# VectorE's attention events at other steps, and scores beside the chunk ahead from chunk 6 instead of chunk 4

## What was changed

`BESIDE_FROM` goes from 4 to 6. For chunks before that, the transposes stand at 0.75 of the interval (before: 0.19) and wait for the same chunk's finished score matrix; the own sums stand at 0.25 (0.38) and their placing at 0.38 (0.5). The scan that makes `prod` becomes an event of its own, `growth`, at 0.8 of the interval ahead (0.6 from chunk 6 on), while `queries` keeps only the product. Among events of one step, VectorE does `result_lo` ahead of `state`. ScalarE's copy of the cross scores waits for the state as well, and the scores' waits are written anew.

```diff
--- before.py
+++ after.py
@@ -54,7 +54,7 @@
 
 FIRST_SIZES = (1, 2, 3, 3, 3, 4, 4, 4)
 RAW_TILES = 1
-BESIDE_FROM = 4
+BESIDE_FROM = 6
 
 
 class EnginePrograms:
@@ -106,7 +106,7 @@
 
 
 def transpose_step(c):
-    return between(c, 0.75 if beside(c) else 0.19)
+    return between(c, 0.75)
 
 
 def cross_step(c):
@@ -114,11 +114,15 @@
 
 
 def place_step(c):
-    return FINISH[c - 1] + 2 if beside(c) else between(c, 0.5)
+    return FINISH[c - 1] + 2 if beside(c) else between(c, 0.38)
 
 
 def same_step(c):
     return FINISH[c - 1] + 2 if beside(c) else between(c, 0.65)
+
+
+def growth_step(c):
+    return between(c - 1, 0.6 if beside(c) else 0.8)
 
 
 def queries_step(c):
@@ -667,6 +671,7 @@
                     wait(act, aa_done, c + 1)
                     wait(act, y_done, c)
                     wait(act, x_lo_done, c - raw_chunks)
+                    wait(act, state_ready, kept(c))
                     nc.scalar.activation(blocks(a_sb, WHOLE, a_cross_at(0, 0), (NT, 2), (1, 2 * HC)),
                                          blocks(att_ps, WHOLE, cross_at(0, 0), (cross_at(1, 0) - cross_at(0, 0), 2), (1, 2 * HC)),
                                          ACT.Copy).then_inc(cross_done, 1)
@@ -794,7 +799,7 @@
                     wait(dve, prod_done, c)
                     nc.vector.reciprocal(seed[:, :, 0:1], after[:, :, 0:1]).then_inc(seed_done, 1)
 
-                def queries(c):
+                def growth(c):
 
                     b = c % 2
                     wait(dve, seed_done, c + 1)
@@ -803,6 +808,10 @@
                                                  part_w(b).rearrange("p j c -> p (j c)"),
                                                  seed[:, :, :].rearrange("p j c -> p (j c)"),
                                                  0.0, ALU.mult, ALU.add).then_inc(prod_done, 1)
+
+                def queries(c):
+
+                    b = c % 2
                     wait(dve, prod_done, c + 1)
                     wait_inputs(dve, c)
                     wait(dve, y_done, c - 1)
@@ -929,24 +938,27 @@
                     dve.wait_ge(w_summed, 1)
                     nc.vector.tensor_copy(w_flag[:, :], x_ps[0][0:1, 0:1]).then_inc(flag_set, 1)
 
-                due = by_step(("state", lambda c: FINISH[c] + 1, [c for c in range(1, CHUNKS) if keeps(c)]),
-                              ("result_lo", lambda c: FINISH[c] + 1, range(raw_chunks, CHUNKS)),
-                              ("own", lambda c: FINISH[c - 1] + 1 if beside(c) else between(c, 0.38), range(1, CHUNKS)),
+                due = by_step(("result_lo", lambda c: FINISH[c] + 1, range(raw_chunks, CHUNKS)),
+                              ("state", lambda c: FINISH[c] + 1, [c for c in range(1, CHUNKS) if keeps(c)]),
+                              ("own", lambda c: FINISH[c - 1] + 1 if beside(c) else between(c, 0.25), range(1, CHUNKS)),
                               ("suffix", lambda c: between(c - 1, 0.38), range(2, CHUNKS)),
                               ("place_own", place_step, range(1, CHUNKS)),
                               ("same", same_step, range(1, CHUNKS)),
+                              ("growth", growth_step, range(2, CHUNKS)),
                               ("queries", queries_step, range(2, CHUNKS)))
 
                 if chunked:
                     nc.vector.memset(minus_one[:, :], -1.0).then_inc(biases, 1)
                     nc.vector.memset(one_half[:, :], 0.5).then_inc(biases, 1)
                     suffixes(0)
+                    growth(0)
                     queries(0)
                     own_sums(0)
                     place_own(0)
                     same_scores(0)
                     suffixes(1)
                     next_state(0)
+                    growth(1)
                     queries(1)
                 else:
                     split_x_lo(FIRST)
@@ -971,6 +983,8 @@
                                     place_own(c)
                                 elif stage == "same":
                                     same_scores(c)
+                                elif stage == "growth":
+                                    growth(c)
                                 elif stage == "queries":
                                     queries(c)
                         if f > 0 and not t.raw:
@@ -1000,7 +1014,7 @@
                     if c > 0:
                         wait_result(pe, c - 1)
                     wait(pe, state_ready, kept(c))
-                    wait(pe, a_ready, c + 1 if beside(c) else c)
+                    wait(pe, a_ready, c + 1 if c > 0 else 0)
                     for j in range(NJ):
                         last = nc.tensor.transpose(tk_part(c, j), k_dec[c % 2][:, j * C:(j + 1) * C], ident[:, 0:P])
                     last.then_inc(tk_done, 1)
@@ -1010,12 +1024,8 @@
                     wait(pe, r_dec_done, c + 1)
                     wait(pe, k_dec_done, 2 * (c + 1))
                     wait(pe, a_ready, c)
-                    if beside(c):
-                        wait_result(pe, c - 2)
-                        wait(pe, k_nat_ready, kept(c))
-                    elif c > 0:
-                        wait_result(pe, c - 1)
-                        wait(pe, k_nat_ready, kept(c + 1))
+                    wait(pe, k_nat_ready, kept(c))
+                    wait_result(pe, c - 2 if beside(c) else c - 1)
                     for n in range(2):
                         for j in IN_TURN:
                             for hh, rows in enumerate(HEADS):
```

## What the kernel has to compute

```python
# attention: B, H, S, D = 4, 8, 768, 48
for t in range(S):
    cur = np.einsum('bhd,bhe->bhde', u[None] * kt, vt)
    y[:, :, t] = np.einsum('bhd,bhde->bhe', rt, state + cur)
    state = wt[:, :, :, None] * state + np.einsum('bhd,bhe->bhde', kt, vt)
# two MLPs on 3072 tokens, 384 -> 2048 -> 384
x = y.transpose(0, 2, 1, 3).reshape(B * S, H * D)
h = x @ w_in
x = np.where(h >= 1, h, np.where(h <= -1, 0.0, (h + 1) ** 2 / 4)) @ w_out
h = x @ w2_in
out = (h / (1 + np.exp(-1.702 * h))) @ w2_out
```

## Baseline

| | before |
|---|---|
| time, median of 3 runs | 919.23 us (918.8 to 920.97) |
| the profiled execution: its time, its span | 921.78 us, 920.0 us |
| TensorE busy | 892.4 us, 97% |
| VectorE busy | 481.7 us, 52% |
| ScalarE busy | 428.1 us, 47% |
| GpSimd busy | 142.2 us, 15% |
| TensorE busy from 0 to 20, 20 to 40, 40 to 60 us | 14.5, 16.2, 16.9 us |
| TensorE busy from 60 to 80, 80 to 100, 100 to 120 us | 15.9, 17.5, 18.8 us |
| TensorE busy from 460 to 900 us | 440.0 us |
| VectorE busy from 40 to 60 us | 16.1 us |

### Its profile

One profiled execution on the slowest core, in us unless ns is written; L12 is line 12 of the kernel. 1 busy time (PEld: TensorE's weight loads), 2 busy tenths in 40 slices (PEclk: granted clock), 3 DMA queues, 4 the chain that ended last, 5 costly groups with the idle time before them and its releaser, 6 DMA issues.

```text
span 920.0 us, 16043 instructions
## 1 busy us (share of the span) xinstructions
PE 892.4 (97%) x6232; PEld 768.0 (83%) x6232; DVE 481.7 (52%) x702; ACT 428.1 (47%) x820; POOL 142.2 (15%) x124
## 2 busy tenths in 40 slices
PE   7887999999999999999999999999999999999997
PEld 4777899999999888888888888888888888888886
DVE  5767756566677656664346553343343343333332
ACT  4655665555655545554466642332332332332322
POOL 4534411123224222330002200000000000000000
PEclk9989999999999999999999999999999999999999
DMA  9633223142331332210043320100200200200001
GB/s 356 231 102 108 69 87 101 51 146 69 95 136 68 99 109 90 84 53 6 5 140 100 103 70 1 49 21 0 69 1 1 70 0 1 69 1 0 35 1 38
DMA packets 37538, 65.17 MB, mean 71 GB/s; under 512 B 2960, under 2 KB 26064, under 8 KB 37456
## 3 DMA queue, kind: packets, MB, share of 16 engines
q1 hardware_dynamic: 37456, 64.07, 21.1%
HBM read 52.36 MB, written 9.44 MB: 67 GB/s over the span
## 4 chain that ended last, share of the span: by engine, by line
PE 91%; DVE 4%; issue 2%; ACT 1%; DMA 1%; POOL 0%; DVEq 0%; SPq 0%; ACTq 0%; POOLq 0%
PE acc L1152 41%; PE hid L1125 40%; PE att L1054 3%; PE att L1030 2%; PE att L1107 1%; PE att L1068 1%; PE att L1005 1%; PE acc L1148 1%; DVE prod L802 1%; DVE suffix L789 1%; PE hid L1120 1%; DMA vv<-in_v 1%; DVE r_dec L810 1%; DVE g_lo L903 0%; DVE a_sb L827 0%
## 5 line engine op out<-in xcount | busy, mean ns | idle before, releaser
L1125 PE MATMUL hid<-x_r,w_hi 128*128 128x512 f32 (+2 forms) x1248 | 357.7, 369 | 0.0
L1125 PEld LDWEIGHTS hid<-x_r,w_hi 128*128 128x128 f32 x1248 | 229.1, 188 | 33.5
L1152 PE MATMUL acc<-g_hi,w_hi 128*128 128x512 f32 (+2 forms) x624 | 234.5, 376 | 4.7 <-DVE g_lo L903 4.7
L1152 PE MATMUL acc<-g_hi,w_raw_r 128*128 128x512 f32 (+2 forms) x624 | 230.3, 369 | 0.0
L1125 PE MATMUL hid<-x_r,w_raw_r 128*128 128x512 f32 (+2 forms) x624 | 230.3, 369 | 0.0
L1152 PE MATMUL acc<-g_lo,w_hi 128*128 128x512 f32 (+2 forms) x624 | 230.3, 369 | 0.0
L903 DVE TENSOR_TENSOR g_lo<-act_r,g_hi 128x512 fp32r<-128x512 f32 (+2 forms) x208 | 151.6, 729 | 84.9 <-PE acc L1152 56.7
L696 ACT ACTIVATE g_hi<-act_r 128x512 fp32r<-128x512 f32 (+2 forms) x208 | 122.8, 591 | 144.0 <-DVE act_r L893 75.8
L897 DVE TENSOR_TENSOR act_r<-hid,act_r 128x512 f32<-128x512 f32 x96 | 66.4, 692 | 176.1 <-ACT act_r L722 176.1
L722 ACT ACTIVATE act_r<-hid 128x512 f32<-128x512 f32 x96 | 57.4, 598 | 189.7 <-PE hid L1125 189.6
L1152 PEld LDWEIGHTS acc<-g_hi,w_hi 128*128 128x128 f32 x624 | 117.4, 188 | 23.7 <-DVE g_lo L903 5.9
(11 more groups left out here) (81 smaller groups left out, 566.4 us busy)
## 6 DMA issues: line engine op xcount, KB each, us to landing
rkw<-in_rkw SPq DMA_DIRECT2D x23, 770.5 KB, 6.0
vv<-in_v SPq DMA_DIRECT2D x24, 640.0 KB, 4.2
w_raw<-in_weights SPq DMA_DIRECT2D x32, 384.0 KB, 5.6
x_scratch<-acc_out SPq DMA_DIRECT2D x24, 192.0 KB, 2.5
rkw<-x_scratch SPq DMA_DIRECT2D x24, 192.0 KB, 3.7
out<-acc_out SPq DMA_DIRECT2D x5, 768.0 KB, 3.7
x_r<-x_r SPq DMA_DIRECT2D x46, 48.0 KB, 2.6
out<-acc_out SPq DMA_DIRECT2D x3, 256.0 KB, 2.5
```

Of the source, the lines that this page charges most:

```text
L1125: last = nc.tensor.matmul(h, w, x[:, kc, part, 0:t.width], start=kc == 0 and n == 0, stop=kc == KC - 1 and n == 2)
L1152: last = nc.tensor.matmul(acc, w, g[:, f % WR, 0:t.width], start=f == 0 and n == 0, stop=f == FS - 1 and n == 2)
```

## Forecast, written ahead of the run

The prediction took TensorE to bound the kernel, 892 of 920 us busy. Gains at the transposes, clock, r_dec and g_lo, less new waits and separate score groups, summed to about 5.8 us less: 913.4 us, 8 in 10 between 906.5 and 919.5.

## Timing with the edit

Change in run time: +0.37%.

| | before | after |
|---|---|---|
| time, median | 919.54 us (918.8 to 920.97, 6 runs) | 923.44 us (922.56 to 924.69, 6 runs) |
| the profiled execution: its time, its span | 921.78 us, 920.0 us | 924.69 us, 923.0 us |
| TensorE busy | 892.4 us | 892.6 us |
| VectorE busy | 481.7 us | 483.1 us |
| TensorE's waits for g_lo | 4.7 us, 5 times | 10.4 us, 12 times |

The change made the kernel slower by 3.9 us: the ratio is 1.0037, with a 95% interval from 1.0027 to 1.0048. I had forecast 913.4 us. TensorE does the same work in the same busy time, so the difference is waiting: its span less its busy time is 27.6 us before and 30.4 us after.

The account below looks back on a forecast made before the run.

Parts of the forecast that it names:

- Nearly all of the rest lies before 120 us. The change acts there.: TensorE's time not busy lies nearly all before 120 us, where attention chunks 1 to 6 are woven into the MLP.
- VectorE's events stand apart, which takes half of the g_lo waits, 1 us.: Spreading VectorE's events takes perhaps half of TensorE's waits like the 1.36 us for g_lo: 1 us gained.
- The transposes no longer meet x_r, 4.1 us.: Transposes of chunks 2 and 3, moved to three quarters of the interval, lose waits of 1.25 and 2.81 us: 4.1 us.
- The new wait for the finished scores: Transposes now wait for the same chunk's same scores; in chunk 1 that adds about 1.1 us.
- the backlog's share: VectorE is nearly full from 36 to 50 us, so 1.5 us comes back as a wait for its gate.
- Half of the 3 us of clock.: Five slow matmul groups up to 55 us, at the lower clock, cost about 3 us; half is gained.
- The wait of 2.04 us for r_dec goes, with the slow groups behind it.: Scores of chunks 4 and 5 leave the finish of the chunk ahead; two thirds of 3.5 us is gained.
- The way to the other side, 922 us: VectorE's backlog moves waits to the scores, lower clock again, three more groups: 922 us; slower by over 0.3%: chance 0.10.

## Review

### Why the prediction was wrong

The main cause of the slower kernel is the early place of the scan that makes prod. It was set to 0.6 of the interval for all chunks from 6 on. In an interval of 5 steps that is a step without the suffix scan (round(0.6 x 5) = 3); in one of 4 steps, from chunk 14 on, it is step 2, where the suffix scan, the placing of the own sums and the same scores stand already. VectorE then has 4.27 us of work ahead of one g_lo where it had 2.83. Before, that g_lo was ready 0.66 us before TensorE came to it; now it comes too late, and TensorE waits about 1 us for it in each of the four intervals of the 384-wide tile from 238 to 310 us, which grew by 5.0 us, from 66.4 to 71.4 us. The 512-wide tiles after it have longer steps, and they lose only about 1 us more, with one wait of 0.51 us at 316 us. Taking the scan back to 0.75 alone made the changed kernel 7.4 us faster, 916.06 us; moving the scan to 0.6 alone made the kernel before 6.1 us slower, 926.3 us. It is the stack and not the early scan as such: in the two 384-wide tiles from 117 to 238 us, where the intervals have 5 or 6 steps, the changed kernel takes 121.66 us with the scan early and 121.65 us with it late.

- *"Nearly all of the rest lies before 120 us. The change acts there."* This is the step that failed. Of the 27.6 us in which TensorE was idle before, some 20 us did lie there (and 5.6 us in the last 20 us), but the change also touches an engine's order where there was no idle time, and can make some. The sum has no term for the chunks from 6 on, though the scan moves for all of them.
- *VectorE's events stand apart, which takes half of the g_lo waits, 1 us.* The sign was wrong: 4.7 us in 5 waits became 10.4 us in 12. Four of these, 3.9 us, are in the 384-wide tile from 238 us on. Between 60 and 120 us the waits for g_lo grew from 4.4 to 5.8 us; at chunk 6 one is 2.10 us that is 0.23 us with the scan late.
- *The transposes no longer meet x_r, 4.1 us.* They do not, but all of it came back. The new wait for the finished scores was put at 1.1 us, in chunk 1, and the backlog's share at 1.5 us. It was 0.57 us in chunk 1 and 4.78 us in chunk 2, as VectorE came to the same scores only at 40.5 us.
- *Half of the 3 us of clock.* Nothing of it: after the wait of 4.78 us the clock stood at its lower level as after the 2.81 us before (0.66 of full speed from 42 to 48 us, and six matmuls in 1.49 us). The term was also not one to count on. The kernel before with only the scan of the chunks from 6 on moved has the same code up to 60 us; it waited 2.80 us at the same transposes, the clock stayed at 1.00 from 50 to 56 us where it was 0.58 in the trace of before, and the first tile ended 1.6 us earlier (62.60 against 64.21 us).
- *The wait of 2.04 us for r_dec goes, with the slow groups behind it.* This held: the 2.0 us for r_dec that are left are one wait in chunk 1, which was 0.77 us before. With everything else as in the faster kernel, having the scores of chunks 4 and 5 outside the finish was worth 4.3 us (920.38 against 916.06 us). By the trace it needs the transposes late: `BESIDE_FROM = 6` alone, in the kernel before, gave 919.26 against 920.06 us, as the transposes of chunk 4 then wait 4.62 us for x_r.
- *The way to the other side, 922 us: VectorE's backlog moves the waits to the scores and the same scores, with the lower clock behind.* Such a wait did come, the 4.78 us of chunk 2 with the lower clock behind it, but it did not make the kernel slower: at 120 us the changed kernel was still 2.8 us ahead. That the size was near, 923.44 us, is luck; the loss is at g_lo, most of it 120 us and more behind the place where the prediction looked.

In medians, the whole change without the early scan gains 4.1 us (920.2 to 916.06 us). The early scan in the intervals of 5 steps costs 1.6 us (917.64 against 916.06 us), by the traces all at chunk 6, where the tile is 256 wide and the same scores of chunk 5 share the step; in intervals of 6 steps 0.6 and 0.75 are the same step. In the intervals of 4 steps it costs 5.8 us (923.44 against 917.64 us). These three steps lead from 920.2 to 923.44 us, 3.2 us; the 3.9 us of the result are against its own runs of before, at 919.54 us. The sum is therefore no check of its own.

What stays open: how much of the loss in the 384-wide tile is the g_lo made longer beside GpSimd. The g_lo takes 1.28 us where it took 0.84, which is 0.44 us of the 1.88 us by which it ends later, and the scan's 1.44 us alone are more than the 0.66 us of room, but no kernel ran without that overlap. The kernel that was to part the two scans in the intervals of 4 steps, with the suffix scan one step earlier, took 938.68 us, since that scan then waits 2.6 to 3.1 us for ScalarE's squares.

### What to carry to other kernels

Where events are placed by a rounded share of an interval, write out the steps for every length of interval and sum each step's work on the engine; a share that spreads at 5 steps stacks at 4. Compare what is added ahead of a result with the room that the result has before the engine that sets the time comes to it, in the narrowest tile, also where the profile shows no idle time: here the room was 0.66 us and the scan added 1.44 us. And a wait that is moved away from one result has to be checked against the next one it asks for: the transposes lost 4.1 us of waiting for x_r and got 5.35 us for the scores.

### What the runs showed of the hardware

A wait of TensorE of 2.10 us, in the same code, was followed by a mean granted clock of 0.79 over 8 us in two traces and of 1.00 in a third; a wait of 2.8 us was followed by 0.58 over 6 us in one trace and by 1.00 in another. The levels are 1.2 and 2.4 GHz: six matmuls took 1.49 us at one, 0.83 us at the other. The Trainium skill ("TensorE: Matmul & The Clock Gate", What's actually happening) has the same two levels, set by how busy the engine has been. The trace agrees on the levels, by the two durations; one and the same wait fell on either side here.

VectorE's two-input instructions took up to twice their time and more beside GpSimd: the suffix scan 2.83 us against 1.23, the g_lo of 384 columns 1.28 us against 0.55. VectorE's next instructions start that much later. Whether TensorE pays for it depends on the room: a g_lo of 1.30 us at 145 us cost it nothing.
